# Reordering the steps of a chunked complex-decay attention across five engines

### Which function is being tuned?

```python
# B, H, S, D = 4, 8, 768, 48
mag = np.sqrt(a_re * a_re + a_im * a_im)
scale = np.minimum(mag, 0.999) / (mag + 1e-06)
a_re_n, a_im_n = (a_re * scale, a_im * scale)
for t in range(S):
    ar, ai = (a_re_n[:, :, t, :, None], a_im_n[:, :, t, :, None])
    new_re = ar * S_re - ai * S_im
    new_im = ar * S_im + ai * S_re
    kv = np.einsum('bhd,bhe->bhde', k[:, :, t], v[:, :, t])
    S_re, S_im = (new_re + kv, new_im)
    y[:, :, t] = np.einsum('bhd,bhde->bhe', q[:, :, t], S_re)
...
# x = y as 3072 rows of 384; an expert layer (8 experts, one per row), then
# h = max(x @ w1, x @ w2, x @ w3); out = h @ w_out
```

### Which lines change?

Each engine does the same operations as before, in another order:

- SyncE: the loads of a_re and a_im for a later half move from the start of an odd step to its end, behind the row store and the loads of v, q and k.
- ScalarE, even steps: `squares(root)` moves ahead of `rounded(m)`, and `decays(m)` is new there; in odd steps `decays(e)` is gone (that work is now done in the even step before) and `onward_out(e)`, `decays(m)` come earlier.
- VectorE: `exact_den`, `exact_rden` and `tangent` of a half move from the even step to the odd step behind it, `log_ratio` and `log_decay` from the odd step to the even step before it; `square_sum` and `faded` move forward within their steps.
- TensorE: in even steps `near(m)` goes ahead of `factors(m)` and `gate_rows`; in odd steps `onward(e)` goes ahead of `key_values(n, 0)`, and `near(m)` ahead of the second pair of transposes.

```diff
--- before.py
+++ after.py
@@ -222,11 +222,6 @@
                 sp.dma_start(y_dram[t * P + b * S:t * P + b * S + P, :], ysb[:, n % 2]).then_inc(y_st[n % 2], 16)
 
             def step(n):
-                h = half((n + 3) // 2 + 2)
-                if n % 2 == 1 and h is not None:
-                    sp.wait_ge(s["flip_ok"], h - 1)
-                    sp.wait_ge(s["ratio_ok"], h - 1)
-                    load_a(sp, h)
                 if 1 <= n <= NT:
                     rows_out(n - 1)
                     if n - 1 + B < NT:
@@ -236,6 +231,12 @@
                     wait(sp, s["q_nat"], n + 2)
                     wait(sp, s["k_nat"], n + 2)
                     load_qk(sp, n + 1 + B)
+                h = half((n + 3) // 2 + 2)
+                if n % 2 == 1 and h is not None:
+                    sp.wait_ge(s["flip_ok"], h - 1)
+                    sp.wait_ge(s["ratio_ok"], h - 1)
+                    load_a(sp, h)
+
             sp.wait_ge(s["q_nat"], 1)
             sp.wait_ge(s["k_nat"], 1)
             load_qk(sp, B)
@@ -383,6 +384,8 @@
                     turned_k(n, 0)
                 if 2 <= n <= NT + 1:
                     x_rows(n - 2)
+                if root is not None:
+                    squares(root)
                 if m is not None:
                     rounded(m)
                 if n < NT:
@@ -398,7 +401,6 @@
                     magnitude(2)
                     absolute(2)
                 if root is not None:
-                    squares(root)
                     nc.scalar.preload_act_table(ACT.Sqrt)
                     magnitude(root)
                 if n == 0:
@@ -409,6 +411,8 @@
                     onward_out(e)
                 if seeded is not None:
                     seed_turn(seeded)
+                if m is not None:
+                    decays(m)
                 if e is not None:
                     steps_out(e)
                 if m is not None:
@@ -425,16 +429,14 @@
                     turned_k(n, 0)
                 if e is not None:
                     nc.scalar.preload_act_table(ACT.Exp)
-                    decays(e)
+                    onward_out(e)
                 if 2 <= n <= NT + 1:
                     x_rows(n - 2)
-                if e is not None:
-                    onward_out(e)
+                if m is not None:
+                    decays(m)
                 if n < NT:
                     turned_q(n, 1)
                     turned_k(n, 1)
-                if m is not None:
-                    decays(m)
                 if logged is not None:
                     nc.scalar.preload_act_table(ACT.Ln)
                     logs(logged)
@@ -632,6 +634,8 @@
                 kept(n, 2)
                 if m is not None:
                     reduced(m)
+                if root is not None:
+                    square_sum(root)
                 if e is not None:
                     rotated(e)
                 across(n)
@@ -641,17 +645,15 @@
                 added(n, 2)
                 kept(n, 3)
                 added(n, 3)
-                if root is not None:
-                    square_sum(root)
                 if seeded is not None:
                     flips(seeded)
                 masks(n)
+                if seeded is not None:
+                    log_ratio(seeded)
                 if e is not None:
                     carried_keys(e)
                 if seeded is not None:
-                    exact_den(seeded)
-                    exact_rden(seeded)
-                    tangent(seeded)
+                    log_decay(seeded)
 
             def odd(n):
                 m = n + 2 if n + 2 < NT else None
@@ -659,6 +661,8 @@
                 logged, angled = half((n + 5) // 2), half((n + 3) // 2)
                 first_state(n)
                 kept(n, 0)
+                if e is not None:
+                    faded(e)
                 if logged is not None:
                     denominator(logged)
                     cap(logged)
@@ -666,17 +670,17 @@
                 kept(n, 1)
                 added(n, 1)
                 kept(n, 2)
-                if e is not None:
-                    faded(e)
+                if angled is not None:
+                    exact_den(angled)
                 across(n)
                 added(n, 2)
                 kept(n, 3)
                 added(n, 3)
+                if angled is not None:
+                    exact_rden(angled)
+                    tangent(angled)
                 if e is not None:
                     rotated(e)
-                if angled is not None:
-                    log_ratio(angled)
-                    log_decay(angled)
                 masks(n)
                 if m is not None:
                     reduced(m)
@@ -844,11 +848,10 @@
                 if e is not None:
                     factors(e)
                 if m is not None:
+                    near(m)
                     factors(m)
                 if 1 <= n <= NT:
                     gate_rows(n - 1)
-                if m is not None:
-                    near(m)
 
             def odd(n):
                 m = n + 2 if n + 2 < NT else None
@@ -856,16 +859,15 @@
                 if n < NT:
                     turned(n, 0, "q")
                     turned(n, 0, "k")
-                if n < NT:
-                    key_values(n, 0)
                 if e is not None:
                     onward(e)
                 if n < NT:
-                    turned(n, 1, "q")
-                    turned(n, 1, "k")
+                    key_values(n, 0)
                 if m is not None:
                     near(m)
                 if n < NT:
+                    turned(n, 1, "q")
+                    turned(n, 1, "k")
                     key_values(n, 1)
                 if 1 <= n <= NT:
                     values(n - 1)
```

### What does the profiler show before the change?

How to read it: one execution, slowest core, us unless ns; L and a number is a source line. 1 busy time by engine, 2 the same in 40 slices (tenths; PEclk the granted TensorE clock), 3 DMA queues, 4 the chain that set the end, 5 groups by cost and what they waited for, 6 DMA issues and landing times. The chain is left out here.

```text
span 1115.9 us, 26170 instructions
## 1 busy us (share of the span) xinstructions
PE 1038.1 (93%) x10470; PEld 892.0 (80%) x10471; DVE 622.7 (56%) x965; ACT 555.0 (50%) x867; POOL 187.4 (17%) x145
## 2 busy tenths in 40 slices
PE   4878898899989998889999999999899999999997
PEld 2556676667767776679999999999888888888886
DVE  5678889887887775456566555566741222121210
ACT  6588787877868554215445554444522122122221
POOL 2212022210221022050111100000012222222222
PEclk9569898886977798899999999999999999999999
DMA  6714343433341320282331232030000000000000
GB/s 136 141 30 101 74 87 79 94 73 73 82 86 37 72 53 20 79 321 78 136 134 48 100 134 107 14 115 0 0 1 29 1 30 1 29 8 22 22 8 29
DMA packets 172043, 74.80 MB, mean 67 GB/s; under 512 B 152864, under 2 KB 165280, under 8 KB 171936
## 3 DMA queue, kind: packets, MB, share of 16 engines
q1 hardware_dynamic: 168864, 63.87, 22.4%
q0 software_dynamic: 3072, 9.44, 2.5%
HBM read 63.86 MB, written 9.44 MB: 66 GB/s over the span
## 5 line engine op out<-in xcount | busy, mean ns | idle before, releaser
L1197 PE MATMUL B<-xT,W 128*128 x1488 | 173.0, 277 | 2.5 <-issue 2.5
L1197 PEld LDWEIGHTS B<-xT,W 128*128 128x128 f32 x1488 | 170.7, 193 | 2.9 <-issue 2.9
L1119 DVE TENSOR_TENSOR W2l<-W,W2h 128x768 fp32r<-128x768 f32 x124 | 113.2, 955 | 37.4 <-ACT W2h L1019 36.5
L1387 PE MATMUL L<-zT,high 128*128 128x512 f32 x324 | 126.8, 391 | 2.6 <-DVE low L1343 2.6
L1387 PE MATMUL L<-zT,low 128*128 128x512 f32 x324 | 126.7, 391 | 0.0
L1387 PE MATMUL L<-zT_low,high 128*128 128x512 f32 x324 | 126.6, 391 | 0.0
L1019 ACT ACTIVATE W2h<-W 128x768 fp32r x124 | 104.7, 847 | 34.0 <-PE B L1215 31.6
L1295 POOL TENSOR_TENSOR h_low<-h_full,hz 128x512 fp32r<-128x512 f32 x36 | 46.4, 1289 | 314.0 <-ACT hz L1328 314.0
L1360 DVE TENSOR_TENSOR m<-L,m 128x512 f32<-128x512 f32 x36 | 24.9, 691 | 130.1 <-PE L L1387 128.9
L1328 ACT ACTIVATE hz<-h_full 128x512 fp32r<-128x512 f32 x36 | 22.8, 632 | 149.2 <-DVE h_full L1366 149.2
L785 PEld LDWEIGHTS KV<-vblk,k3n 64*96 64x96 f32 x768 | 80.7, 185 | 18.1 <-issue 17.4
(11 more groups left out here) (180 smaller groups left out, 1970.7 us busy)
## 6 DMA issues: line engine op xcount, KB each, us to landing
W<-in_moe_w SPq DMA_DIRECT2D x16, 1536.0 KB, 10.2
are<-in_a_re SPq DMA_DIRECT2D x12, 384.0 KB, 3.7
aim<-in_a_im SPq DMA_DIRECT2D x12, 384.0 KB, 5.2
qin<-in_q SPq DMA_DIRECT2D x24, 192.0 KB, 3.1
kin<-in_k SPq DMA_DIRECT2D x24, 192.0 KB, 3.5
vin<-in_v SPq DMA_DIRECT2D x24, 192.0 KB, 2.8
vblk<-in_v SPq DMA_DIRECT2D x96, 48.0 KB, 2.4
attention_rows<-ysb SPq DMA_DIRECT2D x24, 192.0 KB, 2.0
```

Source lines behind the costliest of these rows:

```text
L1119: nc.vector.tensor_tensor(W2l[:, g], w2raw[:, bass.ds(base + g * GC, GC)], W2h[:, g], ALU.subtract).then_inc(s["w2_low_ok"], 1)
L1197: ins = nc.tensor.matmul(banks[2 * p + half][:, j % 4 * P:(j % 4 + 1) * P], W1[:, w, c * FF + j * P:c * FF + (j + 1) * P], xf[:, bass.ds(x ...
L1387: ins = nc.tensor.matmul(out_, stationary(a_, c), moving(b_, c), start=(c == 0 and k == 0), stop=(c == count - 1 and k == 2))
```

### How long did it take before?

| | before |
|---|---|
| median of 3 runs | 1110.7 us (1108.07 to 1117.69) |
| profiled execution | 1117.69 us, span 1115.9 us |
| TensorE busy | 1038.1 us (93%) |
| VectorE busy | 622.7 us (56%) |
| ScalarE busy | 555.0 us (50%) |
| GpSimd busy | 187.4 us (17%) |
| 160 to 220 us: TensorE, VectorE, ScalarE busy of 60 | 51.66, 51.91, 50.48 us, granted clock 0.91 |
| 220 to 280 us: the same | 56.24, 46.65, 45.21 us, granted clock 0.77 |
| 500 to 1116 us: TensorE busy of 616 | 604.85 us, granted clock 1.00 |

### What was predicted before the run?

No attention engine was taken as saturated; steps hand work round, the last wait being TensorE's for ScalarE's tail exponential. Per fast pair -1.2 + 0.9 + 1.4 = +1.1 us, eleven pairs +12 us: 1121 us against 1110.7, range 1096 to 1146.

### What happened to the run time?

Slower: a run takes 4.2% more time than it did.

The kernel became slower: 1159.21 us (median of 4 runs, 1149.94 to 1166.07) against 1109.68 us for the kernel before (4 runs), a ratio of 1.0425 with a 95% interval of 1.0331 to 1.0523. The profiled execution after took 1151.26 us, that of before 1117.69 us.

The account below looks back on a forecast made before the run.

Parts of the forecast that it names:

- Slower, and by a late load: ScalarE, even steps: squares' input, now loaded last in the queue, starts the rounding 2.6 us later; slower by over 1%: chance 0.48.
- When the load lands: Load queue, attention stage: the second load lands 5.2 us after its issue, at about 193.1 us.
- What the late squares hold up: ScalarE's list from squares through rounding to the tail exponential: the tail comes 0.9 us later per pair.
- The near product ahead of the factor products: TensorE, even steps: half of the factor products no longer fill the wait for the tail, adding 1.4 us a pair.
- The clock: TensorE in the attention stage: longer gaps may also lower its clock, which would add; no size given.
- sum of 12 us: Attention stage: +1.1 us per fast pair over eleven pairs makes the kernel 12 us slower.
- The gain in odd steps: TensorE, odd steps: fade exponentials come one step earlier, so the onward product stops waiting, gaining 1.2 us a pair.
- The strongest way to the other side: Attention pairs: if loads land in time, the tail comes 1.7 us earlier; up to 1.5 us gained a pair, about 1095 us.

### Why the prediction had the direction right and the size wrong

**Outcome and main cause.** The kernel went from 1109.68 to 1159.21 us (ratio 1.0425). The main cause is the new place of the loads of a_re and a_im: last in the load queue, while their squares now stand early in ScalarE's list. ScalarE waited 56.3 us for a_im over 8 even steps, and everything behind it in its list with it. With the loads alone put back first that wait was 1.0 us, the kernel took 1129.05 us (ratio 1.0231), and the attention ended at 475.9 us instead of 497.6: about half of the loss. Late loads and early squares alone, made on the kernel before, took 1149.42 us (ratio 1.0359). That wait is not all that late loads cost: made alone on the kernel before, where ScalarE waited 1.8 us for a_im, they had a ratio of 1.0166, and early squares alone had 1.0152. The second cause is the near product ahead of the factor products. Alone on the kernel before it took 1156.97 us, a ratio of 1.0274 on record and of 1.043 from the means of the runs (the kernel before took 1106 to 1135 us on that chip), and its traced attention grew by 37.4 us, against 34.4 us for the whole change. In the changed kernel putting it back gained less (1147.73 us, 1.0334 against 1.0425): near waits 19.7 us for the tail there and 29.4 us where it was moved alone. So each of the two makes most of the loss by itself, and they do not add. Of the traced loss the larger half is TensorE's lower clock.

**Slower, and by a late load: right.** The prediction said that the squares' input would come later than ScalarE wants it. It does, by 7.0 us in the mean of the eight steps. From the prediction's own rows the wait would be 3.7 us: ScalarE free at 192.20 - 2.77 = 189.43, the load landed at 193.1.

**When the load lands: mis-sized.** The prediction had the second load land 6.3 us after the queue began its last earlier issue (193.1 - 186.79). In one even step after, that earlier issue began at 206.56 and the squares could start at 214.36: 7.8 us. The issue of a_re, 0.37 us in the median of the kernel before, took 2.14 us behind the loads of v, q and k, and pushed a_im back. The other part of the longer wait is ScalarE itself, which was free 1.4 us after that earlier issue (214.36 - 6.40 - 206.56) and not 2.6 us:

```profile
206.56 0.58 SPq L188 DMA_DIRECT2D kin<-in_k  x1
...
207.25 2.14 SPq L183 DMA_DIRECT2D are<-in_a_re  x1
...
209.43 1.44 SPq L183 DMA_DIRECT2D aim<-in_a_im  x1
...
214.36 0.84 ACT L288 ACTIVATE seed<-are 128x768 f32<-128x768 f32 x1 [6.40 <-DMA aim<-in_a_im]
```

Page after and page before agree: the median from issue to landing of a_re rose from 3.7 to 4.7 us, of a_im from 5.2 to 5.6 us.

**What the late squares hold up: a path left out.** The prediction followed the delay only down ScalarE's list to the tail (the exponential that the near product waits for) and charged 0.9 us a pair. It did not follow it across to TensorE. The copies of the transposed q and k also stand behind the squares, and the score product needs them. TensorE's weight loads stood 32.7 us before the score product, against 13.1 us before; with the loads early again it was 14.3 us. This is the step that failed for the idle part. The Trainium skill (TensorE: Matmul & The Clock Gate, "Architectural detail: the array is 16× 32×32, not 1× 128×128") says that ScalarE's queue is strictly first in, first out. The trace agrees: in one even step after, the squares start at 175.04 us, having waited 7.01 us for a_im, and the copy of q, which does not use that load and whose product had started at 170.33 us and taken 0.64 us, comes only at 176.99.

**The near product ahead of the factor products: right in kind, too small.** The prediction charged 1.4 us a pair, over eleven pairs 15 us or 1.4%. Alone on the kernel before it cost 2.7% by the ratio on record and 37.4 us in the trace, two to three times that. The gate rows, which near passes too, were left out (0.53 us in one step of before), but what was missing is mainly the clock. With near alone moved the attention after its start-up grew from 423.2 to 460.6 us, of which TensorE's idle time is only 5.3 us (from 43.4 to 48.6) and its busy time 32.1 us (from 379.84 to 411.96, at clock 0.75). In one of its steps the factor products behind near took 2.62 us where the equal half ahead of it took 1.53 us: the clock was 0.50 after the gap.

**The clock: named and not priced.** This is the term of the sum that failed. The prediction closed its sum with "Longer TensorE gaps may also lower its clock in the stage, which would add" and put no number to it. Its sum of 12 us lies near the 14.7 us by which TensorE's idle time grew, but partly by luck, since much of that came over the path it left out. The clock was the larger half: of the 34.4 us by which the attention grew in the trace, 19.7 us are the same matrix work taking 399.53 us instead of 379.84 at a mean granted clock of 0.77 instead of 0.82, and 14.7 us are idle time. The rows of before had the price: 0.77 in the windows 220 to 280 us against 0.91 in 160 to 220 us, with 56.24 against 51.66 us busy for fewer matrix instructions (859 against 980). The times of single runs say the same: at a clock of about 0.895 over the whole span the kernel before took 1129.86 to 1135.35 us in the runs that ran so low, and the changed kernel 1149.94 to 1151.26 us. So some 15 to 21 of the 49.5 us remain at an equal clock, and the rest goes with a lower one; this is an estimate over several chips. The Trainium skill (TensorE: Matmul & The Clock Gate, "HAM oscillation — how this bites in real kernels") describes matmul bursts that start at the half clock each time after a wait for data. This trace agrees in its rhythm. In one even step after, TensorE is busy 1.58 of 4 us while near waits for the tail, and then runs at 0.50:

```profile
221.00:225.00 4.00, 1.58 (x16) 1.51 (x16) 2.39 (x7) 3.96 (x5) 0.00 (x0) 0.87 0.66 143
225.00:229.00 4.00, 4.00 (x20) 3.34 (x20) 1.41 (x2) 1.39 (x6) 1.90 (x2) 0.50 0.55 107
```

**The gain in odd steps: right.** The wait of the onward product for fade, 11.1 us in the attention before, is gone. ScalarE in turn now waits 30.0 us for near before it makes `grow`, the first exponential of that product, against 3.3 us before. What that wait costs, no run isolates.

**The strongest way to the other side did not hold.** It said that with the data in time, early squares take near's wait away and the kernel gains. With the squares alone early, and the loads where they were, near's wait did fall from 16.1 to 3.4 us, and TensorE's idle time from 43.4 to 37.7 us; but there was no gain: the ratio was 1.0152 (1.0089 to 1.0216), and 1.004 over the median of all thirteen runs of the kernel before there. In the profiled execution the matrix work took 401.09 us at a clock of 0.78, against 379.84 us at 0.82: the gain in waits was paid back in clock.

**What stays open.** Why the order lowers the clock. Late loads alone had a ratio of 1.0166 and no new wait; their runs had clocks of 0.906 to 0.923 over the whole span, the four fastest of the kernel before on that chip 0.931 to 0.941. Early squares with early loads ran at 0.899 to 0.909 in nine of ten runs although TensorE's idle time shrank; the kernel before ran at 0.920 to 0.932 in four runs on that chip and at 0.894 to 0.915 in nine, so its own clock moves from run to run by as much. No row shows what decides it. Open too is the share of the remaining moves: with loads late, squares and near in their old places, the attention ended at 482.5 us in the changed order and at 460.0 us in the old one.

### What carries over to other kernels?

When an operation moves ahead in an in-order list, its input must be there at the new place, and what must be followed is not only its own chain but each item behind it and the engines that those feed; moving its load the other way in the same change is the case to look for. Where an engine's clock depends on how it is fed, price every gap twice, once as idle time and once as the stretch at the lower clock that follows, with rows of the same operation at both levels; and measure it, for here less idle time did not always mean a higher clock. In this kernel near was cheaper as the last item of its step than with its wait in front of work that was ready. A ratio between two kernels is no firmer than the spread of the one that it is divided by.

### What did the runs show of the hardware?

- The same matrix work of the attention (6528 or 6529 instructions) kept TensorE busy for 379.84 us at a mean granted clock of 0.82 and 411.96 us at 0.75, and less idle time did not mean a higher clock: 37.7 us idle went with 0.78, 43.4 us with 0.82, 33.8 us with 0.77.
- Behind the loads of v, q and k an issue of the load queue took longer: the issue of a_re had a median of 0.37 us before and 0.79 us after, of a_im 1.35 and 1.69 us. These lines are of the kernel before and of the kernel after (durations in ns, least, median, greatest):

```profile
L183 SPq DMA_DIRECT2D are<-in_a_re x12: 367/368/1999, 0.7 to 312.6; - x12
L183 SPq DMA_DIRECT2D aim<-in_a_im x12: 1052/1350/1748, 1.2 to 313.0; - x12
```

```profile
L183 SPq DMA_DIRECT2D are<-in_a_re x12: 372/786/2142, 0.7 to 371.1; - x12
L183 SPq DMA_DIRECT2D aim<-in_a_im x12: 1264/1694/4028, 1.2 to 372.4; - x12
```
